# Expert table values carried in TensorE registers, the next expert's read between stages of each block

**Profiler page.** One profiled execution on the slowest core, in us unless ns is written; L12 is line 12 of the kernel. 1 busy time (PEld: TensorE's weight loads), 2 busy tenths in 40 slices (PEclk: granted clock), 3 DMA queues, 4 the chain that ended last, 5 costly groups with the idle time before them and its releaser, 6 DMA issues.

```text
span 1401.9 us, 25076 instructions
## 1 busy us (share of the span) xinstructions
PE 1359.4 (97%) x9396; PEld 1210.6 (86%) x9397; DVE 604.4 (43%) x1098; ACT 461.3 (33%) x804; POOL 162.4 (12%) x263
## 2 busy tenths in 40 slices
PE   6999899999999999999999999999999999999996
PEld 5999889999999999988888888888888888888885
DVE  4777656354535444452433424234342343423332
ACT  2677445243434333341312213122221222222221
POOL 1444300000000000046100101001010010100101
PEclk8999899999999999999999999999999999999998
DMA  7897667244536424330100101001010010100000
GB/s 280 281 325 287 242 214 267 110 148 151 180 120 224 165 95 159 113 105 1 42 20 1 60 0 48 12 0 60 0 55 5 0 60 0 60 0 0 30 0 30
DMA packets 46293, 138.39 MB, mean 99 GB/s; under 512 B 6640, under 2 KB 7152, under 8 KB 46256
## 3 DMA queue, kind: packets, MB, share of 16 engines
q1 hardware_dynamic: 17760, 60.86, 12.6%
q0 software_dynamic: 15920, 53.26, 10.3%
q10 hardware_dynamic: 12576, 23.81, 4.8%
HBM read 94.31 MB, written 43.34 MB: 98 GB/s over the span
## 4 chain that ended last, share of the span: by engine, by line
PE 96%; issue 2%; DVE 1%; ACT 1%; POOL 1%; DVEq 0%; POOLq 0%; ACTq 0%
PE psum L1197 29%; PE psum L1198 29%; PE psum L1199 29%; PE psum L1131 2%; PE psum L1207 2%; PE psum L1101 1%; PE psum L1082 1%; PE psum L1093 1%; PE psum L1115 1%; PE psum L1144 0%; POOL out L484 0%; ACT wa_hi L496 0%; ACT x_tok L549 0%; DVE wa_lo L739 0%; PE psum L1155 0%
## 5 line engine op out<-in xcount | busy, mean ns | idle before, releaser
L702 ACT ACTIVATE elu<-psum 128x512 f32<-128x512 f32 x144 | 86.1, 598 | 551.4 <-PE psum L1199 547.0
L984 DVE TENSOR_SCALAR elu<-elu 128x512 f32<-128x512 f32 x144 | 63.4, 440 | 467.2 <-ACT elu L702 467.2
L1197 PE MATMUL psum<-wa_hi,h_hi 128*128 128x512 f32 x576 | 225.2, 391 | 0.0
L1199 PE MATMUL psum<-wa_hi,h_lo 128*128 128x512 f32 x576 | 224.3, 389 | 0.0
L1198 PE MATMUL psum<-wa_lo,h_hi 128*128 128x512 f32 x576 | 224.1, 389 | 0.0
L1197 PE MATMUL psum<-xs_hi,wb_hi 128*128 128x512 f32 x576 | 224.1, 389 | 0.0
L1199 PE MATMUL psum<-xs_hi,wb_lo 128*128 128x512 f32 x576 | 224.1, 389 | 0.0
L1198 PE MATMUL psum<-xs_lo,wb_hi 128*128 128x512 f32 x576 | 224.1, 389 | 0.0
L1197 PE MATMUL psum<-xs_hi,wa_hi 128*128 128x288 f32 (+2 forms) x448 | 144.4, 322 | 10.0 <-issue 9.6
L1197 PE MATMUL psum<-h_hi,wa_hi 128*128 128x288 f32 (+2 forms) x448 | 144.5, 323 | 2.9 <-ACT ranks L512 2.9
L1198 PE MATMUL psum<-xs_lo,wa_hi 128*128 128x288 f32 (+2 forms) x448 | 143.5, 320 | 0.0
(11 more groups left out here) (185 smaller groups left out, 1850.9 us busy)
## 6 DMA issues: line engine op xcount, KB each, us to landing
stage<-in_w_stream SPq DMA_DIRECT2D x80, 512.0 KB, 3.7
qk<-in_qk_t SPq DMA_DIRECT2D x36, 512.0 KB, 5.2
x_in<-rows_dram POOLq DMA_DIRECT2D x13, 1024.0 KB, 6.0
y_dram<-y_out ACTq DMA_DIRECT2D x13, 1024.0 KB, 5.7
v_in<-in_v ACTq DMA_DIRECT2D x36, 260.0 KB, 5.7
rows_dram<-zeros POOLq DMA_DIRECT2D x8, 1024.0 KB, 5.6
x_in<-y_dram POOLq DMA_DIRECT2D x8, 1024.0 KB, 5.5
rows_dram<-zeros POOLq DMA_DIRECT2D x1, 1792.0 KB, 12.0
```

What stands on the lines that cost most here:

```text
L702: act.activation(elu_e[f % 2], mid[f % 4][:, :], ACT.Exp).then_inc(e_made, 1)
L984: dve.tensor_scalar(elu_e[f % 2], elu_e[f % 2], 1.0, -1.0, ALU.min, ALU.add).then_inc(t_made, 1)
L1197: pe.matmul(dst, a[0], b[0], start=first, stop=False)
L1199: return pe.matmul(dst, a[1], b[0], start=False, stop=last)
```

**Timings so far.**

| what | value |
|---|---|
| time, median of 3 runs | 1404.42 us (1402.97 to 1405.69) |
| the profiled execution's own time | 1403.35 us |
| its span in the profile | 1401.9 us |
| TensorE busy (matmul) | 1359.4 us, 97% |
| TensorE's share of the chain that ended last | 96% |
| "issue" in that chain | 2% |
| VectorE busy | 604.4 us, 43% |
| ScalarE busy | 461.3 us, 33% |
| mean granted clock of TensorE | 0.99 |

**Reference program.**

```python
logits = x @ w_gate                       # (4608, 512) @ (512, 8)
e_idx = np.argmax(logits, axis=1)
for e in range(8):
    mask = e_idx == e
    h = np.maximum(x[mask] @ w1[e], 0.0)  # (n_e, 512) @ (512, 1024)
    ye = h @ w2[e]                        # (n_e, 1024) @ (1024, 512)
    out[mask] = gate_w[mask, None] * eom[mask, e, None] * ye
# then: h = out @ w_in; g = elu(h); y = g @ w_out
```

**Change tried.** Before, TensorE reads `FIRST_BLOCK`, `EXTRA` and `STEPS_E` of an expert at the head of each turn of the loop over experts, and once more the last expert's values behind the loop. Now it keeps the number of the block in a register that it raises by one behind each block, and the extra blocks and steps of the expert in two more. They are first filled in the unrolled block, ahead of its last two `down` stages. In each block, ahead of stage 5 and of stage 7, the next expert's two values are read into two further registers, and these are moved over when the expert ends. The table has one row more, of zeros, which the last expert's reads fall on; VectorE fills it at the start.

```diff
-        table = sb("table", [P, E, 5], I32)
+        table = sb("table", [P, E + 1, 5], I32)
...
+            dve.memset(table[:, E, :], 0)
...
+            block_at, extra_blocks, steps_at = (pe.alloc_register(name) for name in ("block_at", "extra_blocks", "steps_at"))
+            next_extra, next_steps = (pe.alloc_register(name) for name in ("next_extra", "next_steps"))
...
                 if f == FC:
                     transpose_rows(1)
+                    pe.wait_ge(table_made, 1)
+                    pe.reg_mov(block_at, 1)
+                    pe.reg_mov(extra_blocks, expert_table(pe, expert_row(0), (EXTRA,))[0])
+                    pe.reg_mov(steps_at, expert_table(pe, expert_row(0), (STEPS_E,))[0])
                 down(0, 0, f - 2, NARROW)
-            pe.wait_ge(table_made, 1)
             with pe.Fori(0, E) as e:
                 e = pe.snap(e)
-                first_b, extra_blocks, steps = expert_table(pe, expert_row(e), (FIRST_BLOCK, EXTRA, STEPS_E))
-                steps_at = pe.to_reg(steps)
-                with pe.Fori(0, extra_blocks + 1) as i:
-                    b = pe.snap(first_b + i)
+                with pe.Fori(0, pe.snap(extra_blocks) + 1) as i:
+                    b = pe.snap(block_at)
...
                     for f in range(FC + 2):
+                        if f == 5:
+                            pe.reg_mov(next_extra, expert_table(pe, expert_row(e + 1), (EXTRA,))[0])
+                        if f == 7:
+                            pe.reg_mov(next_steps, expert_table(pe, expert_row(e + 1), (STEPS_E,))[0])
                         if f == FC:
                             transpose_rows(b + 1)
...
-                    pe.nop()
-
-            last_first, last_extra = expert_table(pe, table[0:1, E - 1, :], (FIRST_BLOCK, EXTRA))
-            all_evacuated = pe.snap(last_first + last_extra + 2)
+                    pe.reg_add(block_at, block_at, 1)
+                pe.reg_mov(extra_blocks, next_extra)
+                pe.reg_mov(steps_at, next_steps)
+
+            all_evacuated = pe.snap(pe.snap(block_at) + 1)
```

More of the change, by code:

```diff
@@ L905, in _ @@
             dve.tensor_copy(early_blocks[:, :], early_sum[:, :])
-            dve.tensor_scalar(table[:, :, FIRST_BLOCK:FIRST_BLOCK + 1], first_block[:, :].unsqueeze(2), 1.0, None, ALU.add)
+            dve.tensor_scalar(table[:, 0:E, FIRST_BLOCK:FIRST_BLOCK + 1], first_block[:, :].unsqueeze(2), 1.0, None, ALU.add)
             for c, src in ((EXTRA, extra), (OFFSET, offset_e), (COUNT, count_e), (STEPS_E, steps_e)):
-                last = dve.tensor_copy(table[:, :, c:c + 1], src[:, :].unsqueeze(2))
+                last = dve.tensor_copy(table[:, 0:E, c:c + 1], src[:, :].unsqueeze(2))
             last.then_inc(table_made, 1)
```

**Effect.** New time over old: 0.9954, so close to no change.

| | before | after |
|---|---|---|
| time, median | 1405.06 us (1402.97 to 1406.66, 6 runs) | 1397.59 us (1395.42 to 1400.29, 6 runs) |
| ratio, with its 95% interval | | 0.9954 [0.9942, 0.9967] |
| the profiled execution's own time | 1403.35 us | 1398.55 us |
| its span in the profile | 1401.9 us | 1397.1 us |
| first matmul of the transposes for block 1 to that for the last block | 169.34 to 597.74: 428.4 us | 171.82 to 592.79: 421.0 us |

By the medians the change made the kernel 7.5 us faster. The ratio, which is not the quotient of the two medians, puts it at 6.5 us, with an interval from 4.6 to 8.1 us. The last line of the table is the stretch in which it acts, and that stretch became 7.4 us shorter; the rest of the profiled execution came out 2.6 us longer in the new trace, nearly all of it (2.5 us) ahead of the stretch.

The account below looks back on a forecast made before the run. TensorE was taken to bound the expert part, with 9.6 us of issue gaps, eight at expert heads; removing the reads there gives about 7 us, the moved reads being hidden. Forecast 1397.5 us, range 1395 to 1402.

Parts of the forecast that it names:

- That the reads, and not the loop turn, make the gaps: Heads of the eight experts: table reads make TensorE's gaps, since boundaries between blocks of one expert turn a loop without one.
- What a read costs: TensorE's table reads at each expert head: 0.30 us each, three 0.9 us, about 1.5 us at the first expert.
- What would be left at the heads: Idle time staying: some 0.9 us at the first expert, 0.6 at the second, 0.2 here and there.
- That nothing else was waited for: Expert part: VectorE and ScalarE are half idle, nothing else is waited for, so the 7 us should reach the end.
- the 7 of the prediction: Reads taken out of all eight expert heads, each by no more than its gap: about 7 us in all.
- The reads moved between stages: Two single reads in each block, 0.3 us each, behind a stage of 24 matmuls: should be hidden.
- The prediction's lead of about 2 us: TensorE's sequencer runs about 2 us ahead, 2.3 us at the first gap; only what exceeds that shows as idle time.
- the strongest way to the other side: 26 reads in 13 blocks, with the width branch, leave about 0.4 us each: 10 us added, 1407.5 us; slower 0.07.

**Why the prediction was right.**

**Main cause.** TensorE's sequencer no longer makes three table reads between the last matmul of one expert and the first of the next. With three reads put back at each head, none between the stages and the rest of the change kept, the kernel took 1406.3 us, 1.0007 [0.9997, 1.0017] of the kernel before; with two reads, 1401.7 us and 0.9972; with none there, 0.9954. The eight gaps at the heads sum to 9.3, 3.5 and 0 us. In time, the new kernel gained 7.5 us by the medians.

**That the reads, and not the loop turn, make the gaps: right.** It was argued from the boundaries between blocks of one expert, which have a loop turn and no gap. Putting back the reads alone brought all gaps back. The turn of both loops takes the sequencer 0.7 us too, but with no reads behind it it left no gap at any head.

**What a read costs: wrong by a factor of 2.5.** The prediction took the 0.30 us of the read's own row. Reads start 0.75 us apart, and one fewer at each head shortened the gaps by 0.73 to 0.78 us. The row is only one of four instructions that reading one value takes: 0.30 us for the load, 0.15 and 0.05 us for register operations, 0.02 us for a check of the value's range, and some 0.06 us between each and the next. The Trainium skill, Perfetto Trace Analysis, section "Per-engine timelines" (Sequencer-only Instruction), says that the profile shows just the execution of such an instruction, and neither its fetch and decode nor its semaphore update; the 0.06 us between neighbouring records agree with that.

**What would be left at the heads: wrong.** 0.9 us at the first, 0.6 at the second and 0.2 at some others were expected to stay. At 0.75 us each, three reads are 2.25 us, longer than all gaps but the first. The first head's reads were longer themselves: 0.50, 0.91 and 0.71 us, and with what goes with them 3.3 us from the first's start, against a gap of 2.37; nothing was left. 9.2 us went there, not 7.

**That nothing else was waited for: wrong.** VectorE and ScalarE at 43% and 33% busy looked free, but that is a mean. In narrow blocks right behind a change of expert, TensorE now asks for the first `h_lo` before it is made: 5.3 us of copying y, splitting a piece and making h stand against 4.7 us of matmuls. That is 0.84 us at one head and 0.78 at another, and making h ahead of the split took both away. A third wait, of 1.06 us, stayed; the chain of waits leads from it over ScalarE's own table reads to a long weight transfer, and which of the two makes it was not tried. Before, the head gaps covered all three. Some 0.3 us came from the two reads in the unrolled block, where the first took 1.09 us; the two kernels with all reads at the heads have none there, and no such gap.

**Why the sum held all the same: two errors that met.** Idle time in the stretch fell from 9.6 to 3.2 us, by 6.3 us. The stretch became 7.4 us shorter because a gap costs more than its row says: at the third head the matmul behind it started 1.37 us after the one ahead of it, 1.24 more than the usual 0.13, where the row says 1.07; there were 9 such stops and are 5, which makes some 0.7 us of the 1.1 between the two. So 9.2 us removed and 3 given back came near the 7 of the prediction, with neither term right: that it came out so close was luck; the measured difference was 7.5 us.

**The reads moved between stages: right that they are hidden.** Single ones left no gap in any block. The prediction's lead of about 2 us was 2.4 us there in a narrow block, and from a single read's start to the next matmul are about 1.4 us by estimate (2.9 us measured with three, less two of 0.75). Three in place of each one left gaps of 0.38 to 0.70 us at all ten places in narrow blocks, and brought the kernel to 1405.49 us, all of the gain lost. So the strongest way to the other side, that a read stalls the sequencer far beyond its 0.3 us, had the mechanism in part right: reading a value holds it 0.45 us longer. Its 0.4 us of idle time at each single read did not come, since what stands between two stages with one read is 1.0 us shorter than the lead; with three it is 2.9 us, and longer than the lead.

**What to carry to other kernels.**

Price a register load by the distance between the starts of neighbouring ones (here 0.75 us on TensorE), not by its row, and ask for the other instructions of its source line. Add what else stands there, such as loop turns (0.7 us) and branches, and hold the sum up to the engine's lead at that very place (2.4 us between stages of 288 columns; 1.8 us at a head, where the loops have turned before the reads): what fits is free, so spread loads out singly and put none where loops turn. Before counting a removed gap as gain, ask of each other engine how long behind the end of the old block its first result comes, against the time in which the bottleneck now asks for it; busy shares of 40% don't answer that. After one bubble is gone, look for a chain with a fixed end (here a weight transfer and another engine's own table reads), since most of what is gained ahead of it is lost there.

**What the runs showed of the hardware.**

- A table read shown as 0.30 us kept TensorE's sequencer for 0.75 us, on ScalarE one shown as 0.28 us for 0.64 us. On both, a load is followed by register operations and a range check from the same source line, with 0.03 to 0.06 us between records.
- TensorE's lead is longer in time when its matmuls are: from the first of three reads at a head, 1.8 us with 0.13 us apiece and 2.4 us with 0.18 us apiece, and 12 matmuls start within it in both cases. This fits with the same three reads leaving 1.07 us behind a narrow block and 0.42 us behind a wide one. Between stages, with no loop turn ahead of the reads, 16 narrow matmuls start within the lead of 2.4 us.
- Early in the expert loop one stage boundary showed an issue gap of 0.38 us before, 0.28 after, 1.26 with three reads put back at the heads, 0.97 with two, 0.66 with three reads between stages, and none with h moved forward. It is one branch of TensorE's sequencer on the block's width. In the kernel before it took 1.98 us at 178.3 us, where the median of the branches on that line is 0.20:

```profile
L1282 PEldq COMPARE_BRANCH  x90: 71/202/1978, 176.2 to 600.5; - x90
```

- In the same order of kernels that branch took 1.98, 2.25, 2.89, 2.61, 2.64 and 1.36 us. Why it is so long, and why its length differs from kernel to kernel, no run shows. The 0.9 us that its gap grew with three reads put back are about half of the 1.7 us by which that kernel came out above the kernel before by the medians, a difference that its interval doesn't hold to be real.
